# The last matmuls of a head's attention moved from slot 4 to slot 5 of the next head

## The edit

The finish goes from slot 4 to slot 5, on PE (`finish_head`) and on VectorE (`move_rows`), and the reciprocal that makes `inv` from slot 3 to slot 4. In slot 5 PE has the scores, the transposes and three tiles' first half of the product with v ahead of the finish; VectorE has its maximum and both `pt_lo` ahead of `move_rows`. The next use of `ps_p` is in slot 0, right behind. Behind the last head the tail has one slot more, with nothing in its new slot but the finish.

```diff
         TURN_AT = [2, 5, 8, 11]
-        FINISH_AT = 4
+        FINISH_AT = 5
         UNROLLED_FROM = 10
...
                     if u in (2, 3) and has_next(i, j):
                         move_bits(1 - j, h + 1, u - 2, ps_p)
-                    if u == 3 and has_last(i, j):
+                    if u == 4 and has_last(i, j):
                         dve.wait_ge(guarded, h)
                         v_.reciprocal(inv[:], sums[:, 1 - j]).then_inc(inverted, 1)
                     if live(i, s, 2, UNITS):
```

## The program it belongs to

```python
def _attn_ref(q, k, v, proj):
    scale = 1.0 / np.sqrt(D)
    q_bits = (np.einsum('bhsd,dk->bhsk', q, proj) > 0)
    k_bits = (np.einsum('bhsd,dk->bhsk', k, proj) > 0)
    q_bucket = np.sum(q_bits * powers, axis=-1)
    k_bucket = np.sum(k_bits * powers, axis=-1)
    mask = q_bucket[:, :, :, None] == k_bucket[:, :, None, :]
    scores = scale * np.matmul(q, k.transpose(0, 1, 3, 2))
    scores = np.where(mask, scores, -1000000000.0)
    scores = scores - np.max(scores, axis=-1, keepdims=True)
    attn = np.exp(scores)
    attn = attn / (np.sum(attn, axis=-1, keepdims=True) + 1e-09)
    return np.matmul(attn, v)

x = attn_out.transpose(0, 2, 1, 3).reshape(B * S, H * D)   # then experts and MLP
```

## Where the time went without the edit

| | |
|---|---|
| time, median of 3 | 839.91 us (839.91 to 841.26) |
| profiled execution | 839.91 us, span 838.2 us |
| busy share of PE, VectorE, ScalarE, GpSimd | 93%, 48%, 40%, 46% |
| finish L551 in the chain that ended last | 2% of the span |

### Its profile

One profiled execution on the slowest core, in us unless ns is written; L12 is line 12 of the kernel. 1 busy time (PEld: TensorE's weight loads), 2 busy tenths in 40 slices (PEclk: granted clock), 3 DMA queues, 4 the chain that ended last, 5 costly groups with the idle time before them and its releaser, 6 DMA issues.

```text
span 838.2 us, 13824 instructions
## 1 busy us (share of the span) xinstructions
PE 778.5 (93%) x4070; PEld 660.7 (79%) x4071; DVE 405.5 (48%) x732; ACT 335.8 (40%) x683; POOL 382.5 (46%) x464
## 2 busy tenths in 40 slices
PE   5899999999999309999999999999999999999996
PEld 4798999999899207888887777888888888888885
DVE  5888888888888502122122122224343344343332
ACT  5778777787878102221222222212222222222221
POOL 3334434443443279599999999529000100010001
PEclk9999999999999759999999999999999999999998
DMA  6566574455352065466675856603000100010001
GB/s 158 125 186 179 135 200 109 112 140 135 84 140 88 13 220 174 136 187 202 194 210 181 256 182 199 210 26 113 13 13 13 51 0 1 1 51 0 1 1 50
DMA packets 70740, 94.06 MB, mean 112 GB/s; under 512 B 32048, under 2 KB 34096, under 8 KB 70704
## 3 DMA queue, kind: packets, MB, share of 16 engines
q1 hardware_dynamic: 61376, 74.99, 31.9%
q10 hardware_dynamic: 7408, 12.29, 4.6%
q0 software_dynamic: 1920, 6.31, 2.0%
HBM read 59.57 MB, written 16.29 MB: 91 GB/s over the span
## 4 chain that ended last, share of the span: by engine, by line
PE 60%; issue 14%; POOL 8%; DMA 7%; DVE 4%; SPq 3%; ACT 2%; POOLq 1%; DVEq 0%; ACTq 0%
PE ps_s L637 9%; PE ps_s L639 9%; PE ps_s L638 9%; PE ps_t L723 5%; PE ps_t L725 5%; PE ps_t L724 5%; PE ps_t L586 4%; POOL w_lo L497 3%; POOL w_hi L493 3%; DMA key_lo_mask<-query_lo_hi 3%; PE ps_s L571 2%; PE ps_s L572 2%; DMA query_lo_hi<-query_hi_mask 2%; PE ps_p L551 2%; PE ps_o L602 2%
## 5 line engine op out<-in xcount | busy, mean ns | idle before, releaser
L526 POOL DMA_INDIRECT out_dram<-out_sb,token_of x12 | 11.7, 971 | 234.8 <-ACT out_sb L878 232.0
L808 ACT ACTIVATE probs<-ps_s,stats 128x768 f32<-128x768 f32 x96 | 95.5, 995 | 42.4 <-POOL stats L444 42.0
L975 DVE TENSOR_REDUCE stats<-ps_s 128x1 f32<-128x768 f32 x96 | 91.5, 953 | 18.0 <-PE ps_s L572 17.2
L988 DVE TENSOR_TENSOR pt_lo<-ps_t,pt_hi 128x384 fp32r<-128x384 f32 x192 | 96.9, 546 | 6.7 <-ACT pt_hi L799 6.5
L799 ACT ACTIVATE pt_hi<-ps_t 128x384 fp32r<-128x384 f32 x192 | 83.7, 490 | 13.3 <-PE ps_t L586 12.8
L497 POOL TENSOR_TENSOR w_lo<-late_stage,w_hi 128x1024 fp32r<-128x1024 f32 x36 | 88.1, 2469 | 0.0
L497 POOL TENSOR_TENSOR w_lo<-stage,w_hi 128x1024 fp32r<-128x1024 f32 x36 | 87.6, 2434 | 0.0
L442 POOL TENSOR_SCALAR stats<-stats 128x1 f32<-128x1 f32 x96 | 21.3, 221 | 138.8 <-DVE stats L975 138.6
L586 PE MATMUL ps_t<-ident,probs 128*128 128x128 f32 x576 | 79.8, 274 | 1.3 <-DVE pt_lo L988 1.2
L637 PE MATMUL ps_s<-w_hi,gT_hi 128*128 128x512 f32 x192 | 76.8, 400 | 0.0
L887 ACT ACTIVATE elu_e<-elu_e 128x512 f32<-128x512 f32 x48 | 30.3, 632 | 115.4 <-DVE elu_e L1162 115.4
(11 more groups left out here) (161 smaller groups left out, 1663.2 us busy)
## 6 DMA issues: line engine op xcount, KB each, us to landing
stage<-in_moe_w_dram SPq DMA_DIRECT2D x72, 256.0 KB, 3.0
late_stage<-in_moe_w_dram SPq DMA_DIRECT2D x56, 256.0 KB, 3.3
key_hi_hi<-query_hi_mask SPq DMA_DIRECT2D x30, 192.0 KB, 3.8
x_slots<-x_rows SPq DMA_DIRECT2D x19, 257.0 KB, 5.0
xg<-x_slots ACTq DMA_DIRECT2D x19, 257.0 KB, 3.9
y_dense<-y_sb ACTq DMA_DIRECT2D x19, 256.5 KB, 3.8
raw_qk<-in_q_dram SPq DMA_DIRECT2D x16, 192.0 KB, 3.2
raw_v<-in_v_dram SPq DMA_DIRECT2D x16, 192.0 KB, 2.6
```

Source lines behind the costliest of these rows:

```text
L808: a(probs[:, s % 4].rearrange("p (h c) -> p h c", h=2), ps_s[:, 2 * (s % 2):2 * (s % 2) + 2, 0:HW], ACT.Exp, bias=stats[:, 2, c], scale=st ...
L975: v_.tensor_reduce(stats[:, 0, c], ps_s[:, 2 * (s % 2):2 * (s % 2) + 2, 0:HW], AX.XY, ALU.max).then_inc(max_found, 1)
L988: v_.tensor_tensor(pt_lo[gb][where], ps_t[:, half, 0:HW].rearrange("p (t c) -> p t c", c=P), pt_hi[gb][where].bitcast(F32), ALU.subtract). ...
```

## Timing with the edit

The edit cost 0.77% of the run time.

The changed kernel takes 847.03 us (845.6 to 847.92) where the kernel before took 840.37 us; the ratio is 1.0077, 95% interval 1.0059 to 1.0094. The prediction was 843.5 us, range 837.5 to 847.5. The profiled execution took 845.25 us against 839.91, so the traces hold 5.3 of the 6.7 us. Of the changed kernel's other four runs, one took 845.6 us at a mean granted clock of PE of 0.976, which is that of the profiled execution, and three took 846.78 to 847.92 us at 0.973. So the missing 1.3 us goes with a lower granted clock, in runs of which no trace was kept.

What follows compares the result with a forecast made beforehand. The prediction took TensorE (PE) to bound the attention stage, with no work removed. A new 0.3 us bank wait in 12 of 15 heads adds 3.6 us, the old stall staying: 843.5 us, range 837.5 to 847.5.

Steps and rivals of the forecast that it cites:

- PE bounds the attention: Attention stage: PE runs almost without a gap at 16.3 to 16.5 us a head; the change removes no work.
- PE reaches the transposes of slot 5 early: Slot 5: PE arrives at about 172.5 us; the first half fits barely, the second waits for its bank, 0.3 us lost.
- the predicted sum of 0.3 us per head: Per head: the old stall in slot 1 stays about as it is, and the new 0.3 us bank wait adds to it.
- The chain behind the finish: Slot 0 to slot 1: finish, 1.38 us, then reduction, two `pt_lo` and `query_lo_hi`, 2.5 us: 3.9 us, as today.
- the old stall: Slot 1: transpose of the next q and k's second half waits for VectorE's `query_lo_hi`, 0.27 us; stays about as it is.
- the whole slot: Before the change, VectorE took up its reduction 1.38 us after the finish and had a whole slot to make that up.
- Heads whose slot 0 waits for a DMA: Slot 0: heads waiting there for a DMA hide the loss, so 12 of 15 heads pay.
- The strongest way to the other side: No bank wait, no slot 1 stall: up to 0.3 us times 15 heads won, 836 us; chance of faster 0.22.
- 3.6 us in all: Whole kernel: 12 of 15 heads lose 0.3 us each, 3.6 us, passed to the end because routing follows attention directly.

## Looking back

### Why the prediction was right, and which of its steps were not

The change made the kernel slower, 847.03 us for 840.37, ratio 1.0077 (1.0059 to 1.0094), within the predicted 837.5 to 847.5. **The main cause is the wait for the banks of the transposed probabilities.** With the finish gone from slot 4, PE comes to the transposes of slot 5 too soon, 0.4 to 0.5 us before the first bank is free: each bank has to go round through ScalarE's `pt_hi` and VectorE's `pt_lo` first, 1.7 us from transposes to transposes, and the scores between them fill only a part. PE, which bounds the attention, loses 0.59 us per head there (the scores of slot 5 with the wait behind them grew from 0.78 to 1.17 us, the transposes from 0.57 to 0.77). With the finish ahead of those transposes, still in slot 5, the wait was gone and the kernel took 834.86 us, ratio 0.9935; with the finish just behind them, but ahead of the product with v, the wait was back and the kernel took 840.33 us, ratio 1.0005.

The balance per head, means of 13 heads, from the two traces: +0.59 bank wait; -0.29 a wait ahead of the old finish, which has gone, and -0.10 for the old finish itself, which took 1.36 us behind that wait and 1.25 without one; +0.17 from slot 0 to the projection of slot 2 (5.59 to 5.76 us); -0.06 waits of slot 0 for its DMA, which made the pieces ahead of it longer by 1.8 us in all before and by 1.1 after. That is +0.31 us, and a head went from 16.41 to 16.73 us. The last finish starts 4.8 us later.

1. *PE bounds the attention, no work is removed, and what counts is waits.* Right. A head follows PE's waits alone; PE's slots 2 to 4 without the transposes took 5.99 and 6.00 us.

2. *PE reaches the transposes of slot 5 early and waits for the banks, 0.3 us.* Right mechanism, half the size: 0.59 us. The error is in PE's arrival: I let it come at 172.5 us, behind a gap that the old finish had made, while the transposes and scores alone bring it there 0.3 us earlier. The time at which the bank comes free was read rightly: in the kernel before, `pt_lo` has emptied the first bank 1.65 us behind the first transpose (170.87 to 172.52 us), in the changed kernel 1.72 us. It is set by the way through both engines: with `pt_lo` put first in VectorE's order of slot 4 the transposes still came 1.72 us after those of slot 4, and with the reciprocal put back the wait stayed (1.15 us for 1.17). PE has to wait for both readers because the bank is written again; the Trainium skill, PSUM — Partial Sum Buffer, section PSUM bank collisions raise a hardware error, asks for semaphores by bank and quadrant, or more simply by bank, as this kernel does. The trace shows the price of the guard, 1.7 us for a way round; no run here shows a collision.

3. *What the old place costs was left out.* The old finish waited 0.29 us per head: the transposes of slot 4 with that wait took 0.86 us before and 0.57 us after, and ScalarE's copy of `o_sb` ended 0.18 us before the finish started. It then ran 0.10 us longer than a finish that had not waited. This gain of 0.39 us offset what the bank wait cost more than predicted (0.29 us) and a part of the late projection below (0.17 us), so the predicted sum of 0.3 us per head came out as measured (0.31). That was luck. The wait is read from the order in time, not tested alone.

4. *The chain behind the finish takes 3.9 us to the second turn of q and k in slot 1, as before, so the old stall stays.* Right in size: 3.79 us before and 3.77 us after (means), while PE needs 3.44 us when VectorE is in time (finish ahead of the product). But it is another stall. Before, VectorE's late reduction of slot 5 made ScalarE's exponentials late, `pt_hi` of slot 0 stood behind them, and VectorE waited for it for 0.48 to 0.61 us in eight of 13 heads; so the whole slot had not made the lag up, as I had it. Now VectorE is late by itself, with no idle time. That both give nearly the same number is luck. The new chain also goes on, which I did not follow: the exponentials of slot 0 come late as well, ScalarE copies the second turn later, and the projection of slot 2 waits; from the second turn to the projection it is 1.98 us, 1.79 before. That is the +0.17. With the finish ahead of the product the whole way was 5.32 us for 5.76 and the change cost nothing (ratio 1.0005). The Trainium skill, PSUM — Partial Sum Buffer, section Engine vs sequencer instructions, says that VectorE's queue is strict FIFO. The trace agrees: the scores of slot 0 were there by 179.30 us, and the reduction that reads them began at 179.74, behind `move_rows`.

5. *Heads whose slot 0 waits for a DMA hide the loss.* In part. Before, slot 0 waited for its DMA in four of 13 heads; by the change these lost 0.10, 0.19, 0.21 and 0.44 us, while of the other nine heads seven lost 0.37 to 0.38 us, one 0.40 and one 0.08.

6. *The strongest way to the other side, 836 us, with no bank wait and no stall in slot 1.* Both conditions failed with the finish last in slot 5. They held with the finish ahead of the transposes, which gave 834.86 us.

7. *3.6 us in all, 12 heads at 0.3 us.* The traces give 4.8 us up to the last finish and 5.3 us in all, as nearly every head pays and not 12; the timed median differs by 6.7 us. Of the last 0.5 us of the traces more than all comes from the clock behind the routing (last section). The 1.3 us by which the timed median exceeds the traced difference goes with the granted clock of whole runs: 0.973 in the three that took 846.78 to 847.92 us, 0.976 in the two that took 845.25 and 845.6 us. Where in those runs the clock was lower was not traced.

### What to carry to other kernels

Before moving a block of matmuls out of a slot, ask what it was covering there: here 1.35 us of finish hid a bank's way round of 1.7 us through two other engines, and the same block moved one slot later gave 834.86, 840.33 or 847.03 us by where in the slot it stood (ratios 0.9935, 1.0005 and 1.0077). Put it where PE would wait anyway, ahead of the wait, and early enough that the engine that reads it does not stand in line for it. Take arrival times without the gaps that the moved block itself caused.

### What the runs showed of the hardware

The chip's clock grant after a pause can add to a difference between two kernels or hide part of it. PE pauses between attention and experts for the routing, and its first matmuls behind that run at the lower of its two levels, 1.2 GHz: the granted clock is 0.50 from 285 us to the first expert matmul at 314.68 in the kernel before, and 0.50 from 289 to 319.30 us in the changed one. Stretches of 10 us, 0.3 us (before) and 0.7 us (after) behind the first expert matmul (314.68 and 319.30 us); the columns are PE, weight loads, VectorE, ScalarE, GpSimd, granted clock, DMA share, GB/s. First the kernel before, then the changed one:

```profile
...
315.00:325.00 10.00, 9.75 (x41) 7.62 (x41) 1.38 (x2) 2.38 (x5) 10.00 (x7) 0.86 0.52 161
...
```

```profile
...
320.00:330.00 10.00, 9.75 (x38) 7.52 (x37) 1.38 (x2) 2.37 (x5) 10.00 (x7) 0.78 0.51 161
...
```

The granted clock is 0.86 and 0.78 of full speed there. The matmuls take 0.63 us each at first, and 0.39 to 0.40 us later on; the long ones last until 317.4 us before and 324.2 us after, 2.7 and 4.9 us from the first. The pause itself was of the same length (a wait of 26.7 and 26.5 us for the first tokens). So the same change of level came 2.2 us later by PE's work. The first expert matmul starts 4.62 us later than in the kernel before, and ScalarE's first copy behind these matmuls (`hid`, L848) 5.57 us later (319.18 and 324.75 us): the clock cost 0.95 us. At the end of the traces the difference is 5.3 us. It has nothing to do with where the finish stands.
